# A fused attention and feed-forward kernel: first chunk in two halves of 256 tokens with attention beside them, and four attention blocks per chunk

### What is the reference?

```python
# 1: attention inside blocks of 64 tokens, 8 heads of 64
scores = q_c @ k_c.T / sqrt(64)
attn = exp(scores - max(scores)); attn = attn / (sum(attn) + 1e-9)
x = (attn @ v_c), heads put side by side: (8, 576, 512)
# 2: layer norm, feed-forward to 2048, residual
xn = (x - mean(x)) / sqrt(var(x) + 1e-6) * g_ln
x = x + maximum(xn @ w_ch1, 0) @ w_ch2
# 3: up to 1024, depthwise convolution of 3 taps along the tokens, gate, down to 512
h = maximum(x @ w_in, 0)
conv_out = sum over k of conv_w[k] * padded_h[:, k:k + 576]
out = (h * sigmoid(conv_out)) @ w_out
```

### What was edited?

- Chunk 0 is worked as two halves of 256 tokens, each through all 16 hidden tiles (`first_chunk(half)`). Ahead of the loop stand only pairs 0 and 1 with their layer norm (and the scores of pairs 2 and 3); the warm-up follows. The turns and values of pairs 2 and 3, and the layer norm of the second half, go into the first half's loop, and part of chunk 1's attention does too.
- In every chunk the scores of a pair are issued together with the values of the pair before, also across the border of two chunks: four blocks of values with scores at f = 3, 5, 7, 9, where before there were five blocks, one of scores alone (f = 2), three of both (4, 6, 8) and one of values alone (10). A last chunk with no next scores has values alone.
- The layer norm steps move (sum, mean, sum of squares and variance at f = 9 to 12, not 10 to 13; in the first half at 5, 7, 8, 10, in the second at 8, 10, 11, 12), `keep_x` moves from f = 2 to 1, and `ln_hi` has a place of its own rather than the one of `prob`.
- `g_ln` is loaded behind the second pair rather than behind the first weights. The first two loads of w1 and of w2 come ahead of the taps of the convolution and of the first group of chunk 1, and the rest behind. The groups of pairs 2 and 3, and their probabilities, lie for a time in the place of the last quarter of w2, whose load waits for the values of pair 3.

```diff
-SCORE_AT = {2 * g + 2: g for g in range(GP)}
-TURN_AT = {f + 1: g for f, g in SCORE_AT.items()}
-VALUE_AT = {f + 2: g for f, g in SCORE_AT.items()}
-KEEP_AT = 2
-SUM_AT, MEAN_AT, SQSUM_AT, VAR_AT = 10, 11, 12, 13
+VALUE_AT = {2 * g + 3: g for g in range(GP)}
+TURN_AT = {f - 1: g for f, g in VALUE_AT.items()}
+KEEP_AT = 1
+SUM_AT, MEAN_AT, SQSUM_AT, VAR_AT = 9, 10, 11, 12
 
 SPLIT_FIRST = 2
+
+FIRST_VALUES = [{3: (0, 2), 5: (0, 3), 13: (1, 0)}, {2: (1, 1), 5: (1, 2), 8: (1, 3)}]
+FIRST_TURNS = [{1: (0, 2), 4: (0, 3), 11: (1, 0)}, {0: (1, 1), 4: (1, 2), 7: (1, 3)}]
+FIRST_KEEP, FIRST_SPLIT = 8, 12
+FIRST_SUM, FIRST_MEAN, FIRST_SQSUM, FIRST_VAR = (5, 8), (7, 10), (8, 11), (10, 12)
 
 ODD_TILES = {3: 0, 5: 1, 6: 2, 7: 3}
 EVEN_TILES = {3: 4, 4: 5, 5: 6, 6: 7, 7: 8}
...
+    def opening(c, gl_):
+        return isinstance(c, int) and c == 0 and gl_ < 2
+
     def ps_val(c, gl_):
-        n = ACC + gl_ % 2 if isinstance(c, int) and c == 0 else ATT
-        return ps[:, n, :]
+        return ps[:, (ACC, ACC + 3)[gl_] if opening(c, gl_) else ATT, :]
 
     def ps_turn(c, gl_):
-        n = ACC + 2 if isinstance(c, int) and c == 0 and gl_ % 2 else ATT
-        return ps[:, n, :]
+        return ps[:, HID + 1 if opening(c, gl_) and gl_ else ATT, :]
 
     def ps_hid(f):
         return ps[:, HID + f % 2, 0:NT]
 
     def ps_score(c, gl_):
-        n = (SCO, HID, HID + 1, ACC + 3)[gl_] if isinstance(c, int) and c == 0 else SCO
+        n = (SCO, HID, ACC + 1, ACC + 2)[gl_] if isinstance(c, int) and c == 0 else SCO
         return ps[:, n, :]
 
     def prob_at_group(c, gl_):
-        return prob_first if isinstance(c, int) and c == 0 and gl_ % 2 else prob
+        return prob_first[:, gl_ // 2, :] if isinstance(c, int) and c == 0 and gl_ % 2 else prob
+
+    def after(c, gl_):
+        return (c, gl_ + 1) if gl_ + 1 < GP else (c + 1, 0)
 
     def group_at(c, gl_):
 
...
+    def part(c):
+        return HALVES[1] if isinstance(c, int) and c == 0 else slice(0, NT)
+
+    def hidden_before(j, half=None):
+        return half * FT if half is not None else (j + 1) * FT
+
+    AHEAD = 2
+
...
-            for gl_ in range(GP):
-                load_group(0, gl_)
+            load_group(0, 0)
+            load_group(0, 1)
+            sp.dma_start(g_sb[:, :], g_ln).then_inc(gain_in, 16)
+            load_group(0, 2)
+            load_group(0, 3)
             load_w1(0)
             load_w2(0)
-            sp.dma_start(g_sb[:, :], g_ln).then_inc(small_in, 16)
-            sp.dma_start(cw_sb[:, :, :], conv_w).then_inc(small_in, 16)
-            for n in range(1, FT // PER_LOAD):
+            load_w1(1)
+            load_w2(1)
+            sp.dma_start(cw_sb[:, :, :], conv_w).then_inc(taps_in, 16)
+            sp.wait_ge(value_done, 1)
+            load_group(1, 0)
+            for n in range(2, FT // PER_LOAD):
                 load_w1(n)
+                if n == FT // PER_LOAD - 1:
+                    sp.wait_ge(value_done, GP)
                 load_w2(n)
             sp.sem_inc(x2_stored, 16)
             for s in range(OST):
                 sp.sem_inc(o_stored[s], 16)
-            with sp.Fori(1, NC) as c:
+            with sp.Fori(1, NC - 1) as c:
                 for gl_ in range(GP):
-                    load_group(c, gl_)
-
-
-            sp.wait_ge(xnl_done, NC * KC)
+                    load_group(*after(c, gl_))
+            for gl_ in range(1, GP):
+                load_group(NC - 1, gl_)
+
+
+            sp.wait_ge(xnl_done, AHEAD + NC * KC)
             sp.wait_ge(x_copied, NC)
             sp.dma_start(wi_raw[:, :, :], w_in.rearrange("(k p) n -> p k n", p=P)).then_inc(weights_in[-2], 16)
 
...
+            def up(j, f, half=None):
 
 
                 weights_ready(pe, 2 * f)
+                cols = slice(0, NT) if half is None else HALVES[half]
                 for k in range(KC):
                     if f == 0:
-                        pe.wait_ge(xnl_done, j * KC + k + 1)
+                        pe.wait_ge(xnl_done, AHEAD if half == 0 else AHEAD + j * KC + k + 1)
                     elif k == 0 and f >= 2:
-                        pe.wait_ge(hl_done, j * FT + f - 1)
-                    mm = split_product(ps_hid(f), w1h[:, f, k * P:(k + 1) * P], w1l[:, f, k * P:(k + 1) * P],
-                                       xnh[:, k, :], xnl[:, k, :], k == 0, k == KC - 1)
+                        pe.wait_ge(hl_done, hidden_before(j, half) + f - 1)
+                    mm = split_product(ps_hid(f)[:, cols], w1h[:, f, k * P:(k + 1) * P], w1l[:, f, k * P:(k + 1) * P],
+                                       xnh[:, k, cols], xnl[:, k, cols], k == 0, k == KC - 1)
                 mm.then_inc(ffn1_done, 1)
 
-            def down(j, f):
-                pe.wait_ge(hl_done, j * FT + f + 1)
+            def down(j, f, half=None):
+                pe.wait_ge(hl_done, hidden_before(j, half) + f + 1)
                 weights_ready(pe, 2 * f + 1)
+                cols = slice(0, NT) if half is None else HALVES[half]
 
 
                 for d in range(KC):
-                    mm = split_product(ps_out(d), w2h[:, f, d * P:(d + 1) * P], w2l[:, f, d * P:(d + 1) * P],
-                                       hh[:, f % RING, :], hl[:, f % RING, :], f == 0, f == FT - 1)
-                    if f == FT - 1:
+                    mm = split_product(ps_out(d)[:, cols], w2h[:, f, d * P:(d + 1) * P], w2l[:, f, d * P:(d + 1) * P],
+                                       hh[:, f % RING, cols], hl[:, f % RING, cols], f == 0, f == FT - 1)
+                    if f == FT - 1 and half != 0:
                         mm.then_inc(ffn2_done, 1)
 
-            def chunk(j, attend):
+            def chunk(j, attend, score_next=False):
                 for f in range(FT):
-                    if attend:
-                        if f in VALUE_AT and f in SCORE_AT:
+                    if attend and f in VALUE_AT:
+                        if score_next or VALUE_AT[f] + 1 < GP:
                             values_and_scores(j + 1, VALUE_AT[f])
-                        elif f in VALUE_AT:
+                        else:
                             values(j + 1, VALUE_AT[f])
-                        elif f in SCORE_AT:
-                            scores(j + 1, SCORE_AT[f])
                     up(j, f)
                     if attend:
                         if f in TURN_AT:
@@ -518,11 +551,35 @@
                         down(j, f - 2)
                     if attend:
                         if f == MEAN_AT:
-                            feature_mean(j + 1, 1, mean_done)
+                            feature_mean(j + 1, 1, mean_done, score_next)
                         if f == VAR_AT:
-                            feature_mean(j + 1, 2, var_done)
+                            feature_mean(j + 1, 2, var_done, score_next)
                 down(j, FT - 2)
                 down(j, FT - 1)
+
+            def first_chunk(half):
+                for f in range(FT):
+                    if f in FIRST_VALUES[half]:
+                        pair = FIRST_VALUES[half][f]
+                        if pair == (1, 0):
+                            pe.wait_ge(std_done, 1)
+                        if pair == (0, 2):
+                            values(*pair)
+                        else:
+                            values_and_scores(*pair)
+                    up(0, f, half)
+                    if f in FIRST_TURNS[half]:
+                        turn(*FIRST_TURNS[half][f])
+                    if half == 0 and f == 2:
+                        pe.wait_ge(sub_done, GP)
+                    if f >= 2:
+                        down(0, f - 2, half)
+                    if f == FIRST_MEAN[half]:
+                        feature_mean(half, 1, mean_done, True)
+                    if f == FIRST_VAR[half]:
+                        feature_mean(half, 2, var_done, True)
+                down(0, FT - 2, half)
+                down(0, FT - 1, half)
 
             pe.wait_ge(const_ready, 3)
             scores(0, 0)
@@ -530,27 +587,21 @@
             turn(0, 0)
             scores(0, 2)
             values(0, 0)
+            scores(0, 3)
             turn(0, 1)
-            scores(0, 3)
             first_mean(0)
             values(0, 1)
-            turn(0, 2)
+            first_var(0)
             first_mean(1)
-            first_var(0)
-            values(0, 2)
-            turn(0, 3)
             first_var(1)
-            first_mean(2)
-            values(0, 3)
-            first_var(2)
-            first_mean(3)
-            first_var(3)
 
             for _ in range(WARM):
                 nc.tensor.matmul(ps[:, ATT, 0:P], ident[:, :], ident[:, :], start=True, stop=True)
-            pe.wait_ge(xnl_done, GP)
-            with pe.Fori(0, NC - 1) as j:
-                chunk(j, True)
+            first_chunk(0)
+            first_chunk(1)
+            with pe.Fori(1, NC - 2) as j:
+                chunk(j, True, True)
+            chunk(NC - 2, True)
             chunk(NC - 1, False)
 
 
...
```

(203 more changed lines are left out.)

83 lines of the change are left out of this document (43 added, 40 removed).

### What does the profiler show before the change?

How to read it: one execution, slowest core, us unless ns; L and a number is a source line. 1 busy time by engine, 2 the same in 40 slices (tenths; PEclk the granted TensorE clock), 3 DMA queues, 4 the chain that set the end, 5 groups by cost and what they waited for, 6 DMA issues and landing times.

```text
span 1311.8 us, 20615 instructions
## 1 busy us (share of the span) xinstructions
PE 1292.9 (99%) x8460; PEld 1100.9 (84%) x8460; DVE 675.0 (51%) x1012; ACT 384.6 (29%) x621; POOL 68.6 (5%) x73
## 2 busy tenths in 40 slices
PE   6899999999999999999999999999999999999999
PEld 5788888888888888888888888888999999989987
DVE  4654553544544545545445445113956656666661
ACT  3533212212312313213213213114733323333330
POOL 0433000000000000000000000402000000000000
PEclk9999999999999999999999999999999999999999
DMA  9120020110110110110120100311111101101001
GB/s 368 34 73 25 32 72 24 38 66 24 56 48 24 56 48 24 56 60 12 56 72 0 56 24 0 133 64 69 37 35 44 68 24 52 68 16 60 32 17 57
DMA packets 29102, 69.65 MB, mean 53 GB/s; under 512 B 2448, under 2 KB 2448, under 8 KB 28560
## 3 DMA queue, kind: packets, MB, share of 16 engines
q1 hardware_dynamic: 24320, 59.79, 12.9%
q10 hardware_dynamic: 4752, 9.44, 1.8%
HBM read 50.35 MB, written 18.87 MB: 53 GB/s over the span
## 4 chain that ended last, share of the span: by engine, by line
PE 98%; DVE 1%; ACT 0%; DMA 0%; issue 0%; SPq 0%
PE ps L380 31%; PE ps L382 30%; PE ps L381 30%; PE ps L430 2%; PE ps L394 1%; PE ps L420 1%; PE ps L550 1%; DMA k_sb<-in_kk 0%; PE ps L462 0%; PE ps L461 0%; PE ps L476 0%; DVE row_max L813 0%; PE ps L468 0%; ACT x_next L688 0%; DVE prob_first L816 0%
## 5 line engine op out<-in xcount | busy, mean ns | idle before, releaser
L877 DVE SCALAR_TENSOR_TENSOR hl<-ps,hh 128x512 fp32r<-128x512 f32 x144 | 99.5, 691 | 328.5 <-ACT hh L634 328.5
L380 PE MATMUL ps<-xnh,w1h 128*128 128x512 f32 x576 | 228.7, 397 | 0.3 <-issue 0.3
L380 PE MATMUL ps<-hh,w2h 128*128 128x512 f32 x576 | 227.5, 395 | 0.0
L382 PE MATMUL ps<-xnh,w1l 128*128 128x512 f32 x576 | 224.7, 390 | 0.0
L382 PE MATMUL ps<-hh,w2l 128*128 128x512 f32 x576 | 224.6, 390 | 0.0
L381 PE MATMUL ps<-xnl,w1h 128*128 128x512 f32 x576 | 224.5, 390 | 0.0
L381 PE MATMUL ps<-hl,w2h 128*128 128x512 f32 x576 | 224.2, 389 | 0.0
L634 ACT ACTIVATE hh<-ps 128x512 fp32r<-128x512 f32 x144 | 85.5, 594 | 417.2 <-PE ps L382 417.2
L380 PEld LDWEIGHTS ps<-xnh,w1h 128*128 128x128 f32 x576 | 108.1, 188 | 24.3 <-DVE xnl L931 0.4
L382 PEld LDWEIGHTS ps<-hh,w2l 128*128 128x128 f32 x576 | 108.1, 188 | 23.2
L382 PEld LDWEIGHTS ps<-xnh,w1l 128*128 128x128 f32 x576 | 108.1, 188 | 22.8
(11 more groups left out here) (104 smaller groups left out, 1842.9 us busy)
## 6 DMA issues: line engine op xcount, KB each, us to landing
qv_sb<-in_qv SPq DMA_DIRECT2D x34, 512.0 KB, 3.4
x_scratch<-x_cur ACTq DMA_DIRECT2D x9, 1024.0 KB, 4.3
y_raw<-x_scratch SPq DMA_DIRECT2D x8, 1152.0 KB, 5.6
out<-o_sb SPq DMA_DIRECT2D x36, 256.0 KB, 2.0
k_sb<-in_kk SPq DMA_DIRECT2D x34, 256.0 KB, 3.5
w_raw<-in_w SPq DMA_DIRECT2D x8, 1024.0 KB, 14.8
wi_raw<-in_w_in SPq DMA_DIRECT2D x1, 2048.0 KB, 7.5
wo_raw<-in_w_out SPq DMA_DIRECT2D x1, 2048.0 KB, 8.5
```

Of the source, the lines that this page charges most:

```text
L380: nc.tensor.matmul(o, wh, xh, start=first, stop=False)
L382: return nc.tensor.matmul(o, wl, xh, start=False, stop=last)
L877: nc.vector.scalar_tensor_tensor(hl[:, f % RING, :], ps_hid(f), 0.0, hh[:, f % RING, :].bitcast(F32), ALU.max, ALU.subtract).then_inc(hl_d ...
```

### How fast was the old version?

| | before |
|---|---|
| time, median of 3 | 1313.09 us (1313.06 to 1313.84) |
| span of the profiled execution | 1311.8 us |
| PE busy | 1292.9 us (99%), 8460 matmuls |
| PEld busy | 1100.9 us (84%) |
| DVE busy | 675.0 us (51%) |
| ACT busy | 384.6 us (29%) |
| POOL busy | 68.6 us (5%) |
| chain that ended last | PE 98%, DVE 1% |
| HBM traffic | 53 GB/s over the span |

### Did it help?

Run time stayed within half a per cent, down by 0.49%.

The changed kernel takes 1308.52 us (median of 5, 1307.16 to 1309.27) against 1313.84 of the kernel before (5 runs): ratio 0.9951, 95% interval 0.9937 to 0.9964. It is faster by 5.3 us, not by the 14.9 forecast, and the time lies above the forecast range of 1293.5 to 1304.5. The spans of the two profiled executions are 1306.6 and 1311.8 us.

What follows compares the result with a forecast made beforehand. TensorE, busy 99% of the span, was taken to bound the kernel. The terms -14.3 + 4.7 + 2.7 + 1.0 - 9.0 summed to -14.9 us, so 1298.2 us, range 1293.5 to 1304.5.

Steps and rivals of the forecast that it cites:

- The start: Ahead of the chunk loop: second pair's variance near 26.8 us, first product near 33.5 instead of 47.86, 14.3 us saved.
- The halves' own cost: First chunk: 768 256-column matmuls at 0.120 us take 92.2 us against 87.5, +4.7; attention of two pairs moved inside, +2.7.
- The way to slower that was named: First chunk: 256-column products paced by 188 ns weight loads, 144 us for 768, +57, time about 1350; slower had chance 0.03.
- The stalls in the first chunk: First chunk: GpSimd's low parts, two of 1.3 us per step of 2.9, follow closely; 1 us of stalls allowed.
- The later chunks: Seven later chunks: merging lone scores with lone values removes a block of 1.28 us from each, -9.0 us.

### Why was the prediction wrong, and what it had right?

**The main cause.** GpSimd makes the low parts of the weights w1 and w2 by subtraction during the first chunk. This splitting slows VectorE's operations between SBUF tensors two to three times. In the kernel before a tile of the first chunk takes some 5.5 us (24 products of 0.228) and hides it; in halves a tile takes 2.9 us (24 of 0.120); layer norm and softmax stand ahead of the next ReLU in the queues of VectorE and ScalarE, and so the ReLU comes too late. TensorE then waits and drops to half clock. With the low parts of w1 and w2 left out the changed kernel took 1297.86 us, 10.7 less than the 1308.52 of the whole change (ratios to the kernel before 0.9870 and 0.9951), while the kernel before did not gain from the same cut (ratio 0.9998). With the low parts made but neither read nor waited for, it took 1305.89: by the spans (1306.6, 1303.5 and 1295.7 us) 7.8 of 10.9 us are the slowing of VectorE and 3.1 the waits for the low parts. By the ratios (0.9951, 0.9941 and 0.9870) they are 9.3 and 1.3 us, so the larger share is VectorE's by either reading, and the smaller is not clear of noise.

The mechanism fits the Trainium skill, "SBUF — State Buffer", section "Who interferes with whom": VectorE has a read and a write port of its own and shares a second pair with GpSimd, and an instruction with two SBUF inputs contends with a GpSimd instruction that reads SBUF. By that rule the scaling, the sums and the normalising product suffer and an operation that reads PSUM and one SBUF tensor doesn't, and the traces agree: 1297 against 482 ns, 1330 against 426, 1491 against 692, and 419 against 423. That the shared pair is the reason was not tested apart from this pattern of lengths.

**The start: right, a little too small.** The prediction had the first product 14.3 us earlier, with the second pair's variance at 26.8 us and the warm-up last. It stood 15.7 us earlier, at 32.17. The variance ended at 25.10, and the warm-up at 31.79, so that the last thing waited for was not the warm-up but the second pair's normalised low part, for 0.4 us. The splitting has its hand in this too: without low parts the product followed the variance by 6.46 us instead of 7.07, with no wait. The start differs from run to run as well: with only the block of chunk 1's first pair moved, the variance ended at 24.21 us.

**The halves' own cost: right.** The prediction took 0.120 us for a 256-column matmul, by a line through 288 and 512 columns, and +4.7 us for the chunk, with +2.7 for the attention moved into it. The trace has 0.120. Without low parts the chunk took 109.29 us with one wait of 1.8 in it, so 107.5 without waits, where 99.49 and these two terms make 106.9, 0.6 less. The way to slower that was named, that weight loads pace these products, did not happen.

**The stalls in the first chunk: the step that failed.** The prediction saw that GpSimd's low parts would follow closely, two of 1.3 us in a step of 2.9, and allowed 1 us of stalls. It weighed GpSimd only as a supplier of weights, and not what its work does to VectorE, though the kernel before showed it: its normalising products in the first chunk took 1503 ns and those of the prologue 691. Nor did it follow the queues of ScalarE and VectorE through a step of half the length. The first chunk cost 19.6 us where 8.4 were forecast. Of the 11.2 us between them, 9.8 went when the low parts were left out (119.10 to 109.29 us from the first product to the first ReLU of chunk 1); the other 1.4 are a wait of 1.8 us for the low part of a layer-norm sum in the second half, which stays without the splitting, beyond the 1 us allowed, and the 0.6 named above.

**Half clock.** No term stood for it. After 3.6 us without work TensorE ran at 0.50 from 85.6 us until past 90. In these 5 us its products stood 0.21 us apart instead of 0.12, so some 2.2 us of the loss are this (estimate from these distances).

**The later chunks: right.** Forecast were 9.0 us, from seven blocks of 1.28 us merged away. From the first ReLU of chunk 1 to the end the kernel took 1155.33 us against 1164.45, so 9.1, and one of these chunks takes 95.20 us where it took 96.49. With the old first chunk and only the later chunks changed it took 1304.66 us (ratio 0.9920, 0.9903 to 0.9937).

**The sum.** -15.7 + 19.6 - 9.1 = -5.2 us, the difference of the spans. The first chunk in halves is by itself a loss of 3.9 us (its end, the first ReLU of chunk 1, moves from 147.35 to 151.27); all that the change gains comes from the later chunks. Without low parts that ReLU comes at 140.35 us, 7.0 earlier than in the kernel before: that is what the early start would bring if the splitting were out of its way.

**What did not explain it.** With the attention block of chunk 1's first pair moved from the 14th tile of the first half to the start of the second the time was 1306.86 us, with an interval that overlaps the changed kernel's (0.9921 to 0.9954 against 0.9937 to 0.9964). With the last weight tiles cast early on ScalarE it was 1309.68, and TensorE waited 4.1 us for VectorE in place of 3.6 for GpSimd. Moving one link moves the wait. Which of VectorE's slowed operations cost most was not tried one by one, and neither was a splitting done at another time or by another engine.

### What carries over to other kernels?

A stage can carry hidden work beside it for nothing as long as its steps are long. Before halving the steps, add up each engine's work of one step, in queue order and at the length it has beside its neighbours, and compare the sum with the new step. Look in the rows of before for one operation with two lengths (here 1503 and 691 ns) and find out who slows it: it is free today and may set the pace tomorrow. And take parts of a change that act at different places one by one; here one part gained 9.1 us and the other lost 3.9.

### What did the runs show of the hardware?

- VectorE's operations beside GpSimd's subtractions took about the length of one such subtraction, whatever their own: 1.24 us each for four scalings of 256 columns (4.96 us on the chain) that take 0.48 alone, and 1.49 for a product of 512 columns that takes 0.69, beside subtractions of 1.3 to 1.5 us. This would fit turns taken instruction by instruction rather than a shared rate; no run here separates the two.
- Even a 128x8 operation of one SBUF input and a constant (the term added to the row sums) took 805 ns there against 171 once GpSimd was done, so two SBUF inputs are not the only sign to look for.
- Waits need not be long to cost clock: in one execution with the block moved, 1.8 us of waiting from 134.3 us on were followed by more than 3 us at 0.50. The changed kernel waits as long at the same place, from 134.0 to 135.8 us, and its clock stays at 1.00. Three other executions of the kernel with the block moved, whose waits were not recorded, had a mean clock of 0.999 to 1.000 where this one had 0.997, and were 1.8 us faster (1306.75 to 1306.86 against 1308.65).
